# Turning k of the first pair before q has landed, and copying its parts in two portions

**Profile.** One profiled execution on the slowest core, in us unless ns is written; L12 is line 12 of the kernel. 1 busy time (PEld: TensorE's weight loads), 2 busy tenths in 40 slices (PEclk: granted clock), 3 DMA queues, 4 the chain that ended last, 5 costly groups with the idle time before them and its releaser, 6 DMA issues. The chain is left out here.

```text
span 1462.1 us, 24513 instructions
## 1 busy us (share of the span) xinstructions
PE 1355.9 (93%) x7653; PEld 1196.8 (82%) x7653; DVE 862.8 (59%) x1622; ACT 625.0 (43%) x1527; POOL 373.6 (26%) x303
## 2 busy tenths in 40 slices
PE   3699999999999999729978999998999999999998
PEld 2588888888888888617867888878999999999997
DVE  2589999999999998684433444445632323232222
ACT  2478888888888887421234001004411111111111
POOL 2212222222222221677779105022101010200000
PEclk7799999999999999959989999999999999999999
DMA  7646665555555555248557213015400000000000
GB/s 165 140 108 138 136 136 129 125 126 131 125 125 125 125 125 134 85 148 245 181 184 231 88 47 105 22 44 164 125 29 15 30 15 31 15 9 14 0 22 22
DMA packets 125023, 144.91 MB, mean 99 GB/s; under 512 B 48352, under 2 KB 90848, under 8 KB 122912
## 3 DMA queue, kind: packets, MB, share of 16 engines
q1 hardware_dynamic: 109872, 103.37, 28.9%
q10 hardware_dynamic: 11648, 29.36, 6.3%
q0 software_dynamic: 3440, 11.27, 2.7%
HBM read 84.48 MB, written 19.66 MB: 71 GB/s over the span
## 5 line engine op out<-in xcount | busy, mean ns | idle before, releaser
L585 ACT ACTIVATE p_hl<-ps_t 128x512 fp32r<-128x512 f32 (+1 forms) x336 | 196.1, 586 | 93.5 <-PE ps_t L759 90.7
L709 DVE TENSOR_TENSOR p_hl<-ps_t,p_hl 128x512 fp32r<-128x512 f32 (+1 forms) x336 | 217.3, 667 | 28.2 <-ACT p_hl L585 23.6
L759 PE MATMUL ps_t<-ident,probs 128*128 128x128 f32 x1296 | 197.5, 274 | 12.7 <-DMA gate_rows<-in_moe_w_output_gate 12.1
L833 PE MATMUL ps_o<-p_hl,v_hl 128*128 128x512 f32 x576 | 205.8, 438 | 1.2 <-DVE kept_rows L659 1.2
L759 PEld LDWEIGHTS ps_t<-ident,probs 128*128 128x128 f32 x1296 | 161.0, 141 | 39.3 <-issue 12.8
L601 ACT ACTIVATE probs<-ps_s_late,neg_max 128x384 f32<-128x384 f32 x288 | 165.1, 578 | 29.2 <-DVE neg_max L652 27.2
L1661 ACT ACTIVATE silu<-ps_g 128x384 f32<-128x384 f32 x72 | 35.4, 492 | 315.4 <-PE ps_g L1767 315.4
L867 PE MATMUL ps_s_late<-kq_t 128*128 128x384 f32 x640 | 159.7, 361 | 8.4 <-ACT probs L601 7.6
L1714 DVE TENSOR_TENSOR silu<-ps_g,silu 128x384 f32<-128x384 f32 x72 | 40.1, 557 | 211.3 <-ACT silu L1661 211.3
L1083 POOL TENSOR_TENSOR w_parts<-raw_w,w_parts 128x1024 fp32r<-128x1024 f32 x56 | 132.1, 2399 | 97.8 <-ACT w_parts L1156 97.8
L1156 ACT ACTIVATE w_parts<-raw_w 128x1024 fp32r<-128x1024 f32 x56 | 58.3, 1057 | 216.3 <-POOL w_parts L1083 95.0
(11 more groups left out here) (198 smaller groups left out, 2840.8 us busy)
## 6 DMA issues: line engine op xcount, KB each, us to landing
raw_w<-in_moe_w ACTq DMA_DIRECT2D x56, 512.0 KB, 4.2
kq_t<-kept_rows SPq DMA_DIRECT2D x32, 608.0 KB, 6.3
kq_t<-kept_rows SPq DMA_DIRECT2D x32, 320.0 KB, 7.1
raw_k<-in_k SPq DMA_DIRECT2D x32, 288.0 KB, 5.6
raw_v<-in_v SPq DMA_DIRECT2D x16, 576.0 KB, 4.9
kq_t<-kept_rows SPq DMA_DIRECT2D x32, 288.0 KB, 6.6
raw_q<-in_q SPq DMA_DIRECT2D x32, 256.0 KB, 4.0
y_by_slot<-x_out SPq DMA_DIRECT2D x25, 256.0 KB, 2.0
```

Of the source, the lines that this page charges most:

```text
L585: nc.scalar.activation(p_hi[prob_ring(kind, m)][:, 0:w], T[ring(kind, j)][:, 0:w], ACT.Copy).then_inc(hi_ready, 1)
L709: nc.vector.tensor_tensor(p_lo[n][:, 0:w], t[:, 0:w], p_hi[n][:, 0:w].bitcast(F32), ALU.subtract).then_inc(t_free, 1)
L759: last = nc.tensor.transpose(dst[:, n * P:(n + 1) * P], src, ident[:, :])
L833: last = nc.tensor.matmul(O[:, :], v_hl[v_par][:, c * P:(c + 1) * P], part[:, :], start=(i == 0 and n == 0), stop=(i == CH - 1 and n == 1))
```

**Old kernel.**

| | us |
|---|---|
| time, median of 3 runs | 1472.66 |
| lowest and highest run | 1468.29, 1474.95 |
| the profiled execution's own time | 1463.9 |
| its span in the trace | 1462.1 |
| busy time of TensorE's matmuls | 1355.9 (93%) |
| busy time of VectorE | 862.8 (59%) |
| busy time of ScalarE | 625.0 (43%) |
| busy time of GpSimd | 373.6 (26%) |

**Computes.**

```python
def _attn_ref(q, k, v):               # q, k, v: (4, 8, 1152, 64), float32
    q_pool = q.reshape(B, H, S // 2, 2, D).mean(axis=3)
    scores = scale * np.matmul(q_pool, k.transpose(0, 1, 3, 2))
    scores = scores - np.max(scores, axis=-1, keepdims=True)
    attn = np.exp(scores)
    attn = attn / (np.sum(attn, axis=-1, keepdims=True) + 1e-09)
    return np.matmul(attn, v)

x = attention result, as rows of 512  # 2304 x 512
x = _moe_ref(x, ...)                  # 8 experts, hidden width 1024
x = _moe2_ref(x, ...)                 # silu(x @ w_gate) * (x @ w_val) @ w_out
```

**Patch.** The two loads of k for the first pair count on a semaphore of their own, `first_k_loaded`; TensorE waits for it alone before groups 0 and 1, and for q's loads and sums before group 2. All later waits on `kq_loaded` lose the 32 counts of these two loads. The first pair's three copies per head become five: once two groups are split, eight chunks of k are copied (high and low, both heads), and once all four are split, what is left. Waits on `kq_copied` count the two additional copies.

```diff
-        KQ_DMAS, X_DMAS, COPIES = 6, 3, 3
+        KQ_DMAS, X_DMAS, COPIES, FIRST_COPIES = 6, 3, 3, 5
+        def copied(p):
+            return 16 * (COPIES * p + FIRST_COPIES)
...
-                                     ).then_inc(kq_loaded, 16)
+                                     ).then_inc(first_k_loaded if isinstance(p, int) and p == 0 else kq_loaded, 16)
...
+                early = GROUP_CHUNKS[1][1] * P
+
+                def copy_first(h, rows, at, end, src_at):
+
+                    src = parts[h * D:h * D + D].bitcast(F32)
+                    sp.dma_start(kq_t[0][rows, h * HEAD + at:h * HEAD + end].bitcast(F32), src[:, src_at:src_at + end - at]
+                                 ).then_inc(kq_copied[h], 16)
+
+                upper, lower = slice(0, D), slice(D, P)
+                sp.wait_ge(t_free, 2)
+                for h in range(2):
+                    copy_first(h, upper, 0, early, 0)
+                    copy_first(h, lower, 0, early, LO_K)
+
                 sp.wait_ge(t_free, GROUPS)
-                copy_parts(0)
+                for h in range(2):
+                    copy_first(h, upper, early, HEAD, early)
+                    copy_first(h, lower, early, CH * P, LO_K + early)
+                    copy_first(h, lower, CH * P, HEAD, CH * P)
                 load_kq(1)
...
-                    pool.wait_ge(kq_loaded, 16 * KQ_DMAS * (p + 1))
+                    pool.wait_ge(kq_loaded, 16 * KQ_DMAS * (p + 1) - 32)
...
-                            pe.wait_ge(kq_loaded, 16 * KQ_DMAS * (p + 2))
+                            pe.wait_ge(kq_loaded, 16 * KQ_DMAS * (p + 2) - 32)
...
-                pe.wait_ge(kq_loaded, 16 * KQ_DMAS)
-                pe.wait_ge(q_summed, 2)
+                pe.wait_ge(first_k_loaded, 32)
                 for g in range(GROUPS):
+                    if g == 2:
+                        pe.wait_ge(kq_loaded, 16 * KQ_DMAS - 32)
+                        pe.wait_ge(q_summed, 2)
```

More of the change, by code:

```diff
@@ L230, in attention @@
         kq_loaded = sem("kq_loaded")
+        first_k_loaded = sem("first_k_loaded")
         v_loaded = sem("v_loaded")
@@ L405, in _ @@
                 for h in range(2):
-                    sp.wait_ge(kq_copied[h], 16 * COPIES * PAIRS)
+                    sp.wait_ge(kq_copied[h], copied(LAST))
                 store(LAST - 1, 0, "last")
@@ L576, in take @@
                             for h in range(2):
-                                act.wait_ge(kq_copied[h], 16 * COPIES * (p + 1))
+                                act.wait_ge(kq_copied[h], copied(p))
                         group_hi(step[1], ring(kind, j))
@@ L861, in scores @@
                     if tile in (0, QT) and b == 0:
-                        pe.wait_ge(kq_copied[tile // QT], 16 * COPIES * (p + 1))
+                        pe.wait_ge(kq_copied[tile // QT], copied(p))
                     ops = operands(par, tile)
```

**Effect.** Run time stayed within half a per cent, down by 0.35%.

| | before | after |
|---|---|---|
| time, median of 20 runs each, us | 1468.46 | 1463.28 |
| lowest and highest run, us | 1463.41, 1474.95 | 1458.64, 1469.17 |
| span of the profiled execution, us | 1462.1 | 1460.8 |

The ratio is 0.9965 with a 95% interval of 0.9952 to 0.9977, that is 3.4 to 7.0 us less. The kernel before was run 17 more times beside the change, and its median of 20 runs lies 4.2 us under the 1472.66 us of its first three.

A forecast was written before the change was run, and what follows sets the result against it. The prediction took the attention to be a TensorE and ScalarE chain following the first score, so a first score 3.4 us sooner reaches the end once: 1472.66 - 3.4 = 1469.3 us, range 1464.0 to 1474.0 us.

The forecast's parts named there:

- The starting time: Time of the kernel before, from which the gain was subtracted: 1472.66 us.
- the gain: Whole program: the first score's lead, 3.4 us, taken off the end once, 0.2% less.
- what the first score gains is what the end gains: First score to end: its 3.4 us reach the end once; pair 1's loads, behind the same copies, move with them.
- from the first score on the attention is a chain of TensorE and ScalarE work: Attention after the first score: a TensorE and ScalarE chain that everything later follows, so the 3.4 us should reach the end.
- k lands at about 6.3 us, the first portion is issued at 9.6 us and the rest at 13.8 us: Opening of the first pair: first portion issued at 9.6 instead of 15.38 us, the rest 1.6 us sooner.
- the first score stands behind 1,728 KB at 200 KB per us: First pair's copies: 1,024 KB first portion plus head 0's 704 KB rest; 9.6 + 2 + 8.6 = 20.2 us, 3.4 us sooner.
- The 2 us of latency: First pair's copies: estimated latency part of head 0's 8.2 us from issue to landing, leaving about 200 KB per us.
- the lead is passed on once, not once per pair: Attention across pairs: the first score's 3.4 us reach the end once, without being gained again at each pair.
- head 1's early portion stands in head 0's way: First pair's copies: 512 KB of head 1 ahead of head 0's rest; about 1475 us; slower by over 0.5%, chance 0.04.
- The other half of it: Opening: a short early TensorE burst lets the clock rise later against the scores; part of the 1475 us case, chance 0.04.
- the clock may rise at another time against the work: First scores, at half clock 0.50: the moment the clock rises may move by some us against the work.

The follow-up runs named there:

- run 17: Not a label but a count: the unchanged kernel before was run 17 more times beside the change; its median of 20 runs is 1468.46 us.

**Why the prediction was wrong.**

The prediction said 1469.3 us, in a range of 1464.0 to 1474.0; the changed kernel takes 1463.28 us. It said 3.4 us less; it is 5.2 us less, with an interval of 3.4 to 7.0 us.

The main cause of the measured outcome: the first score comes 3.51 us sooner (23.58 to 20.07 us), 1.75 us of it by turning k as soon as k has landed and 1.76 us by copying its first eight chunks ahead of the rest. On top of that TensorE used to wait for the sums of pair 1's q before it could turn pair 1's k, and no longer does, since pair 1's loads got on their way 4.90 us sooner: another 1.04 us. A batch of scores that ran at the higher clock adds 0.47 us. So pair 1's turning starts 5.03 us sooner (37.09 to 32.06 us), and 5.08 us are still there at the last pair's copies (549.29 to 544.21 us). Everything between passes that lead on once, through a 12 us stop of TensorE for the gate rows (small weights of the mixture of experts), which lie at the end of the same queue.

Two terms of the sum were off, and either alone would have left the time inside the range. The starting time was 4.2 us too high (1468.46 - 3.4 = 1465.1 us), and the gain was sized 1.8 us too small (1472.66 - 5.2 = 1467.5 us).

Step by step:

- The starting time, 1472.66 us, was the larger part of the miss. It was the median of three runs that lay 6.7 us apart; over 20 runs the kernel before has 1468.46 us. The profiled execution's 1463.9 us had been at hand as a further sign that three runs leave several microseconds open.
- That what the first score gains is what the end gains, with pair 1's loads merely moving along, is the step that failed in the mechanism, with 3.4 us where 5.1 us were measured at the last pair. The loads' place in the queue was read rightly, but not who waits for them. They moved by 4.90 us (24.87 to 19.97 us), with the end of the copies' issue. Before, the sums of pair 1's q were done at 36.94 us, and the turning stood 13.51 us behind the first score, waiting for them; with the change they are done at 30.35 us, before TensorE gets there, 11.99 us behind its first score. Of these 1.52 us, 1.04 us are the wait and 0.47 us the clock.
- That from the first score on the attention is a chain of TensorE and ScalarE work, and everything follows the first score, was wrong. With head 0's copies sent ahead of head 1's the first score came another 0.92 us sooner (19.15 us), and TensorE restarted 2.32 us later (68.02 against 65.70 us), because pair 1's loads were issued 1.94 us later. With pair 1's loads held back the first score was 3.89 us ahead of before and pair 1's turning only 2.71 us, as were its q sums. What the end follows is when pair 1's groups are turned, which is the later of two things: its q sums, and TensorE's own way of 12.0 to 12.5 us from the first score.
- That k lands at about 6.3 us, the first portion is issued at 9.6 us and the rest at 13.8 us was right: TensorE started on k at 6.59 us, the first portion was issued at 9.91 us, the fourth group split at 13.64 us.
- That the first score stands behind 1,728 KB at 200 KB per us, at 20.2 us, 3.4 us sooner, came out at 20.07 us, 3.51 us sooner, but in part by luck. From the first copy to the first score the sum had 10.6 us, and three executions with these copies took 10.16 to 10.27 us; k landing 0.3 us late made up for it. Where k landed sooner, in the two other executions, the first score came at 19.69 and 19.39 us. The 2 us of latency in that sum were a guess that fitted; the Trainium skill, DMA: Bandwidth & Descriptors, section Anatomy of one DMA, puts a fixed part of about 2.0 us on each DMA of GpSimd's path, and no run here measures a copy of SyncE's queue without its bytes.
- That the lead is passed on once, not once per pair, was right: from the restart to the last pair it went from 5.30 to 5.08 us.
- That head 1's early portion stands in head 0's way was the prediction's way to end slower. It costs the first score 0.2 to 0.9 us: with head 0 first it came at 19.15 us, with the change's order at 20.07, 19.69 and 19.39 us in three executions. The other half of it, that the short early burst of TensorE makes the clock rise later, did not show: in four of the five traces with k turned early the second batch of late scores ran faster (1.17 to 1.18 us for four matmuls), and in the three with k turned late it took 1.65 us.
- That the clock may rise at another time against the work was seen, without a fixed sign. In the profiled executions it added 0.47 us before pair 1's turning and about 1.0 us between the turning and pair 1's copies, and took 2.4 us at the end of the attention; with the gate rows loaded early in both kernels the second of these was absent.

What stays open: the traces account for 5.1 us of lead up to the last pair, but in both traces of the full change (as it stands, and with the gate rows loaded early) 2.4 and 2.8 us of the lead were lost at the end of the attention, where the clock fell to half and the last 18 products took 3.33 and 3.67 us instead of 2.21 us. One trace of each kernel can't say whether that is chance. From the first matmuls of the expert stage on, the program takes 817.4 to 822.7 us in seven traces and 830.4 us in the eighth, a spread larger than the change. The interval of the runs, 3.4 to 7.0 us, is also wider than the 1.5 us between the gain of the first score and that of pair 1's turning. That the additional lead holds rests on the traces alone: 5.08 us at the last pair against 3.51 us at the first score, and 4.43 against 3.90 us in the pair without the wait for the gate rows. Why the higher clock came in that one batch of scores stays open too.

**What to carry to other kernels.**

A time saved at the opening is to be followed through the DMA queue as well as through the busiest engine: list what the queue issues in order, and ask of each entry who waits for it next. Here the entries behind the first pair's copies (pair 1's loads, and at the end the small gate rows) set when TensorE went on, and an order that served the first score best had TensorE restart 2.32 us later. A long stop that both kernels show, such as the 12.09 us for the gate rows, is worth more than the change under study: loading them where the queue was idle took the kernel before from 1467.47 to 1453.46 us, and to 1449.49 us with the change on top; the Trainium skill, DMA: Bandwidth & Descriptors, section Rules for kernel authors, has it as "Issue the DMA early, do compute, wait on its semaphore late", and these runs agree: in the kernel before the move is worth 14.0 us. And count the predicted time from enough runs: the median of three lay 4.2 us off that of 20 here, more than three quarters of the effect.

**What the runs showed of the hardware.**

A stop costs more than its length. After the wait for the gate rows the changed kernel's first four transposes took 1.11 us and its next products 1.20 us, where the same work took 0.65 and 0.71 us with no stop ahead of it. The windows of 52 to 66 us show the same, first with the stop, where the granted clock is 0.70 on average, then without it; columns as in the windows above.

```profile
52.00:66.00 14.00, 1.16 (x7) 0.79 (x6) 2.21 (x5) 1.22 (x5) 2.03 (x4) 0.70 0.79 179
```

```profile
52.00:66.00 14.00, 13.85 (x87) 11.77 (x86) 12.96 (x25) 11.95 (x34) 2.10 (x4) 1.00 0.96 241
```

From going on to the fourth group of transposes the same work took 6.45 us after the stop (65.70 to 72.15 us) and 4.24 us without it (53.18 to 57.42 us), 2.2 us more; in the kernel before it is 6.28 against 4.21 us, 2.1 us more. How much of this a shorter stop would cost no run here shows.

The granted clock that a trace shows for the first 40 us can't be trusted. In the kernel with two portions and k turned late the window of 24 to 42 us has a granted clock of 1.00, and the view of the score's line shows its matmuls in the same stretch at 522 ns, which elsewhere in these traces goes with 0.50 (and some 335 ns with 1.00):

```profile
24.00:42.00 18.00, 13.86 (x42) 11.30 (x43) 9.03 (x19) 8.34 (x27) 9.61 (x12) 1.00 0.55 122
```

```profile
L889 PE MATMUL ps_s_late<-kq_t x20: 522/522/690, 24.8 to 39.9; 128*128 128x384 f32 x20
```

In the kernel before with the gate rows loaded early the column has 1.00 between 26.1 and 33 us too, while four such matmuls took 1.65 us. So there the length of a known matmul tells the level (1.2 or 2.4 GHz) and the clock column does not. The Trainium skill, TensorE: Matmul & The Clock Gate, section Seeing it yourself, warns that the clock's events in a trace can be unreliable; this trace agrees.

How long an issue on SyncE's queue takes depends on what was issued ahead of it: the two loads of pair 1's k took 3.45 us to issue right behind the copies of before, 1.96 us right behind those of the changed kernel, the first of which had gone out 5.47 us earlier, and 1.37 us after the queue had rested for 4.85 us. A load that is issued later can so lose less than its delay, as it was with pair 1's loads held back: issued 4.76 us after the changed kernel's, with q sums only 3.88 us later.
